# Four weight units in place of ten ahead of the experts' first gathered rows, the rest behind four tiles' rows, and six more idle-time products

## The diff under test

SP now issues four units (14 to 17) after the last pair; then waits until each of the two row buffers has been filled twice (32), so until tiles 0 to 3 have their rows; then issues units 18 to 23, and goes on with expert 3 as before. TensorE has twelve unread products in place of six after the second list.

```diff
@@ -28,6 +28,8 @@
+GAP = 4
@@ -397,11 +399,13 @@
-            for n in range(sum(EARLY), 6 * UNITS):
+            for n in range(sum(EARLY), sum(EARLY) + GAP):
                 load_early(n)
 
             for par in range(2):
-                sp.wait_ge(xg_in[par], 16)
+                sp.wait_ge(xg_in[par], 32)
+            for n in range(sum(EARLY) + GAP, 6 * UNITS):
+                load_early(n)
             sp.wait_ge(scores_done, QUADS)
@@ -1262,7 +1266,7 @@
             pe.wait_ge(idx_done, 1)
             pe.wait_ge(hot_gate_done, 1)
             list_tiles(64, hot_gate).then_inc(gates_done, 1)
-            keep_busy(6)
+            keep_busy(12)
```

## The program it belongs to

```
# attention: 2 batches x 8 heads x 768 x 64, window |i-j| < 16, and one max-pooled key / mean value per block of 32
a = softmax(concat(masked scores_l, scores_s + log(32)));  x = a @ concat(v, v_sum)    -> 1536 x 512
# experts, one per token, only where x @ w_skip > 0 (8 experts, 512 -> 1024 -> 512)
y[mask] = gate_w[mask] * (relu(xc[mask] @ w1[e]) @ w2[e]);  out[do_compute] = xc + y
# dense layer, 512 -> 2048 -> 512
h = x @ w_in;  g = h where h >= 1, 0 where h <= -1, (h+1)^2/4 between;  return g @ w_out
```

## The kernel as it stood

| what | value |
|---|---|
| median of three runs | 493.11 us |
| the profiled execution | 492.58 us, span 490.9 us |
| TensorE busy | 454.3 us (93%) |
| VectorE, ScalarE, GpSimd busy | 219.9, 192.2, 87.9 us |
| queue of SP's DMAs | 64.49 MB, 38.7% of 16 engines' span |
| TensorE's mean granted clock | 0.976 |

### Profiler output for the unedited kernel

The page is one execution under the profiler, slowest core; times in us unless marked ns, Lnnn a source line. Parts: engine busy times, 40 slices in busy tenths (PEclk is TensorE's granted clock), DMA queues, the critical chain, the costliest instruction groups (busy, mean ns, idle before and its releaser), DMA issues.

```text
span 490.9 us, 10535 instructions
## 1 busy us (share of the span) xinstructions
PE 454.3 (93%) x3902; PEld 342.9 (70%) x3902; DVE 219.9 (45%) x531; ACT 192.2 (39%) x407; POOL 87.9 (18%) x136
## 2 busy tenths in 40 slices
PE   6899998767999988789999999999999999999995
PEld 6777776633443533578888888888888888888884
DVE  5687777711223221435665555443314544333332
ACT  8565654001222211435545544433323344333332
POOL 6765553021443533100000000000000000000000
PEclk9899999788999999999999999999999999999998
DMA  8999998979976296190000100300000001000002
GB/s 228 228 307 340 271 288 281 364 276 395 391 263 246 79 388 269 42 406 28 0 3 0 41 3 1 128 0 0 0 21 21 0 29 57 0 0 0 0 0 85
DMA packets 30626, 67.27 MB, mean 137 GB/s; under 512 B 3400, under 2 KB 9552, under 8 KB 30592
## 3 DMA queue, kind: packets, MB, share of 16 engines
q1 hardware_dynamic: 28960, 64.49, 38.7%
q0 software_dynamic: 1344, 1.76, 1.1%
q10 hardware_dynamic: 288, 0.52, 0.3%
HBM read 60.03 MB, written 7.73 MB: 138 GB/s over the span
## 4 chain that ended last, share of the span: by engine, by line
PE 56%; DMA 1%; DVE 0%; issue 0%; ACT 0%; DVEq 0%; POOLq 0%; SPq 0%
PE bank L1390 9%; PE bank L1391 9%; PE bank L1392 9%; PE bank L1371 9%; PE bank L1369 9%; PE bank L1370 9%; PE bank L1353 1%; DMA xrow<-x_rows 1%; DMA x_rows<-y_out,sidx 0%; PE bank L1065 0%; DVE x_sb L1024 0%; DVE stage L1035 0%; ACT x_sb L710 0%; DVEq L323 0%; POOLq L323 0%
## 5 line engine op out<-in xcount | busy, mean ns | idle before, releaser
L1390 PE MATMUL bank<-w_r,ghi 128*128 128x512 f32 x192 | 76.7, 399 | 0.0
L1391 PE MATMUL bank<-w_r,ghi 128*128 128x512 f32 x192 | 75.9, 395 | 0.0
L1392 PE MATMUL bank<-w_r,glo 128*128 128x512 f32 x192 | 75.9, 395 | 0.0
L1369 PE MATMUL bank<-x_sb,w_r 128*128 (+1 forms) x192 | 75.2, 392 | 0.7 <-DVE x_sb L1024 0.7
L1371 PE MATMUL bank<-x_sb,w_r 128*128 (+1 forms) x192 | 75.8, 395 | 0.0
L1370 PE MATMUL bank<-x_sb,w_r 128*128 (+1 forms) x192 | 75.1, 391 | 0.0
L1044 DVE TENSOR_TENSOR act_g<-act_g,clipped 128x512 f32<-128x512 f32 x48 | 33.3, 693 | 77.3 <-ACT clipped L728 77.3
L727 ACT ACTIVATE act_g<-bank,minus_c 128x512 f32<-128x512 f32 x48 | 33.0, 688 | 87.1 <-DVE clipped L1042 87.1
L1046 DVE TENSOR_TENSOR glo<-act_g,ghi 128x512 fp32r<-128x512 f32 x48 | 33.2, 692 | 34.8 <-ACT ghi L731 34.8
L731 ACT ACTIVATE ghi<-act_g 128x512 fp32r<-128x512 f32 x48 | 30.3, 632 | 37.8 <-DVE act_g L1044 22.8
L1042 DVE TENSOR_SCALAR clipped<-bank 128x512 f32<-128x512 f32 x48 | 33.0, 687 | 26.6 <-PE bank L1371 26.6
(11 more groups left out here) (172 smaller groups left out, 577.5 us busy)
## 6 DMA issues: line engine op xcount, KB each, us to landing
w_f<-w SPq DMA_DIRECT2D x64, 512.0 KB, 8.6
v_sb<-vW SPq DMA_DIRECT2D x8, 585.0 KB, 7.1
w_f<-w_in SPq DMA_DIRECT2D x8, 512.0 KB, 10.8
w_f<-w_out SPq DMA_DIRECT2D x8, 512.0 KB, 11.5
k_raw<-kT SPq DMA_DIRECT2D x8, 400.0 KB, 7.1
q_sb<-qT SPq DMA_DIRECT2D x16, 192.0 KB, 9.2
x_rows<-x_pair SPq DMA_DIRECT2D x8, 384.0 KB, 5.3
out<-stage SPq DMA_DIRECT2D x12, 256.0 KB, 2.2
```

The lines of the kernel that those rows point to most:

```text
L1369: mm(bank[f % 2][:, :], hi, x_hi, start=(c == 0), stop=False)
L1390: mm(bank[4 + i][:, :], hi, w_hi, start=(f == 0), stop=False)
L1391: mm(bank[4 + i][:, :], hi, w_lo, start=False, stop=False)
L1392: last = mm(bank[4 + i][:, :], lo, w_hi, start=False, stop=(f == F2C - 1))
```

## A guess before measuring

TensorE bounds the dense stage, whose start hangs on the expert stream, itself TensorE-bound except for holes at its beginning. 492.58 - 5.4 (earlier tile 1 layer) - 1.6 (full clock) = 485.6 us, range 482.0 to 489.6.

## Timing with the edit

Change in run time: -1.1%.

The changed kernel takes 487.27 us (median of 20 runs, 482.6 to 492.53), the kernel before 494.41 (20 runs, 489.55 to 499.28). The ratio is 0.9886, with a 95% interval of 0.9863 to 0.9910: 5.6 us less (4.4 to 6.8). The forecast was 485.6 us, a range of 482.0 to 489.6, and 7.0 us of gain. In a later series the same kernel had a ratio of 0.9845 (0.9798 to 0.9891). The profiled execution took 484.56 us, span 482.8, against 492.58 and 490.9; it is 2.7 us under the median of its kernel, the one before 1.8.

A forecast was written before the change was run, and what follows sets the result against it.

The forecast's parts named there:

- The two holes and where they come from: TensorE idle before tile 0, then waiting 2.26 us for tile 2's rows; tile 1's first layer to come 5.4 us earlier.
- the sum: Start to tile 1's first layer: 5.4 us earlier, plus 1.6 us from that layer at full clock, together 7.0 us.
- Tile 0's landing: First gather, at 97.15: rows land after 2.6 us in place of 6.4 on emptied engines, copy at 100.1.
- the signs that I had named for being wrong: Gather over 4 us on idle engines, TensorE waiting for expert weights, or more than two tiles waiting for rows after 120.
- The unread products: Before tile 0's transpose: 24 records end by 102.36, set the transpose at 102.4, cost 2.3 us, close 3.3 us idle.
- The clock: First layers of tiles 0 and 1 at full clock, 1.93 us each; 1.6 us gained on tile 1's.
- The rival of the low clock: Clock at 1.2 GHz over two layers all the same: 3 us given back, 488.6 us; chance 0.2.
- SP's wait and the weights: SP resumes after tile 3's rows, at 107.5; no TensorE wait for weights, cost nothing, at least 10 us cover for expert 2.
- Gathers under the longer load: From tile 4 on, about ten tiles gather under load; between 1.1 us gained and 2.2 lost, taken as nothing.
- the rival of late gathers: From tile 4 to about 158 us the longer load makes every gather late: 496.4 us; chance 0.08.
- The stops: Tile 0's second layer, 1.10 us stop taken as instruction fetch; 0 to 1.1 us possible gain, kept in the forecast.
- The rival in which company on the DMA engines costs a gather nothing: First gathers take 6 us for their own reason or by packet turns: no change, 492 to 493 us; chance 0.12.

The follow-up runs named there:

- the two other kernels with a wait of over 3 us for tile 2: Kernel before with only twelve unread products in place of six, ratio 1.0083; changed kernel with SP waiting for 16 in place of 32, ratio 1.0022.
- The kernel with two units under way: Against the changed kernel with six unread products: SP keeps at most two weight units in flight from expert 5's weights on; median 499.1 us, ratio 1.0151.
- the first half: Changed kernel with SP waiting for 16 in place of 32, so only the backlog before the first gather is cleared; median 491.5 us, ratio 1.0022.
- the late weights left out: Against the changed kernel with six unread products: one sixteenth of the columns loaded for experts 5 to 7 and the dense layer's first half; 480.5 us, ratio 0.9779.

## Afterwards

### Why the prediction was right

**The two holes and where they come from.** Right. From the first gather to tile 1's first layer the sum had 106.9 - 97.15 = 9.75 us, measured 9.62; to tile 2's first layer 22.82 - 7.0 = 15.8, measured 15.73. That both agree to 0.1 us is in part luck: tile 0's transpose came 0.5 us sooner than in the sum (4.79 us after the first gather, for 102.4 - 97.15 = 5.25), and the stretch behind it was 0.3 to 0.4 us longer.

**Tile 0's landing.** Mis-sized, without effect. I took 2.9 us from gathers late in the kernel; the copy came 4.07 us after the gather on idle engines, and 3.9 to 4.6 us after it in the other ten kernels with the new order. This is one of the signs that I had named for being wrong, a gather of over 4 us on idle engines: the forecast survives it only since the unread products ended later than the rows came. With six products TensorE did wait for these rows, 0.7 to 1.3 us. The 6.55 us of before were about 4.1 of its own and 2.5 of backlog, not 2.9 and 3.7. Why the first gather takes longer than later ones stays open.

**The unread products.** The price was right (2.94 us for 24 records, 3.2 allowed), the use was open. With six, TensorE idles 0.7 to 1.3 us and the clock stays. What the twelve add is that TensorE stops a dozen records sooner in its program, for 1.1 to 1.4 us.

**The clock.** Right: 1.00 over both layers and 1.93 us each, 1.6 us of gain. In the two other kernels with a wait of over 3 us for tile 2, the layer behind it took 3.15 and 3.64 us. The rival of the low clock did not come about.

**SP's wait and the weights.** Right at nothing: SP resumed at 105.2, 9.9 us after the first gather (10.4 forecast), and TensorE waited for no weight. But the cover that I quoted was for experts 2, 3 and 6. The tight one is expert 7, the last in line, which can go only when expert 2's slot is free (158.5) and is wanted at 182; the forecast followed the load only to expert 6 and 158, and left out expert 7 and the dense layer's first half right behind it. The kernel with two units under way showed what a slower load does to it.

**Gathers under the longer load.** Right at nothing, and the rival of late gathers is out: VectorE waited for rows nine times after 118, 8.0 us in all, and TensorE lost none of it; the 1.08 of before was not repeated.

**The stops.** The first was kept in the sum and stayed, 1.36 for 1.10. What I gave no thought, though the rows before have one of 2.04 us, is that there are more of them behind, and that with the slow layers they are worth some 7 us (3 to 10) of the stretch to the dense layer. In the profiled pair they gave back 0.8 net: a stop of 3.63 us and a slow layer near 169, for 1.94 and 2.04 us before.

**The sign and the size.** 5.6 us (4.4 to 6.8) by the first ratio, 7.6 (5.4 to 9.9) by the second, medians 7.1 and 6.6 apart. 7.0 fits the second and lies just above the first. I can't tell a loss behind tile 2 from the scatter there. The 8.0 us between the two profiled executions are no measure: 1.9 of them lie ahead of the first gather. The rival in which company on the DMA engines costs a gather nothing is out: with SP's units started just ahead of it a gather's rows took 6.05 us, and 3.28 without them.

### What to carry to other kernels

When small transfers on the critical path share the DMA engines with bulk loads, both ends have to be cleared: the backlog in front of the first and the refill that its landing sets off. Up to tile 2's first layer the one alone gave 2.2 us and the other 2.9, both together 8.8 to 9.1. Then look at the load that is last in line, since here that one, and not the nearest, was the first to starve when the load was slowed. And compare halves of a change at equal surroundings: against the kernel before, with its six unread products, the first half seemed to be worth 0.2 us.

### What the runs showed of the hardware

TensorE's stops that the profile puts down to issue move with the number of instructions ahead of them: twelve further records moved one from the second layer back to the sums of the parts, in all five kernels that have them, whether those records cost 1.3 us or next to nothing. They lengthen with the load of the DMA engines (up to 3.6 us; none after 112 us with the late weights left out), and each of those looked at has a 16 KB packet of the instruction queue 1 to 4 us ahead of its end. The reverse does not hold: in the change such packets were moved at 112 to 114, 132 to 134 and 174 to 176 too, at a DMA share of 1.03 to 1.05, and TensorE was busy without a break behind them. So the packet alone does not make a stop, and the fetch as its cause is argued, not shown.

The first gather's rows were copied 3.9 to 4.6 us after it went out on idle engines, in eleven kernels; later gathers landed in 2.6 us.

Code that a change does not touch, the attention ahead of the first gather, ended anywhere from 95.25 to 101.67 us in fourteen profiled executions.
